# A fused attention, SoLU and Mish kernel: its prologue cut into finer steps, with a second probability buffer

## The chip, the cores and the metric

The kernel runs on one core of one Trainium2 chip. Its engines are TensorE (PE in the profile: matmuls, and PEld for its weight loads), VectorE (DVE), ScalarE (ACT), GpSimd (POOL) and SyncE (SP, which issues nearly all DMAs). The metric is the device time of one execution in microseconds.

## The reference

Attention over 4 batches, 8 heads, 576 tokens and 64 numbers a head, with a mask by blocks of 64; then a SoLU layer with a layer norm, then a Mish layer, both on 2304 tokens of 512 numbers:

```python
scores = np.where(block_i >= block_j, q @ k.T / 8, -1e9)      # per batch and head
attn = softmax(scores);  x = (attn @ v)                       # -> 2304 x 512
h = x @ w_in;  solu = h * softmax(h)                          # 1024 wide
x = ((solu - mu) / np.sqrt(var + 1e-6) * g_ln) @ w_out        # moe_*
h = x @ w_in;  g = h * np.tanh(softplus(h))                   # 2048 wide, moe2_*
out = g @ w_out
```

Everything is float32. The kernel splits each operand of a matmul into two float16 halves (hi and lo) and adds three products (hi hi, lo hi, hi lo), so each operand needs a cast on ScalarE (`..._high`) and a subtraction on VectorE (`..._low`).

## The kernel before

**Work.** Attention is cut into 20 tiles (five of up to 128 queries for each batch, heads in four pairs) and these into 60 units: tile 0 takes four pairs at once, tile 1 two, the others one. A unit goes through `score` (TensorE, L741 and L752), `max` (VectorE, L923), `exp` (ScalarE, L1100), `invert` (L930, L932), `high` and `low` (the halves of the probabilities, L1114 and L949; for tile 0 also `scale`), `turn` (SP, a DMA transpose of the halves, L622) and `value` (TensorE, L780). `x_high` and `x_low` (L956) split a finished tile's output.

The 2304 tokens make 9 groups of two tiles of 128. A group goes through `solu_in` (TensorE, L801; four steps for each tile: two halves of the 1024 columns, two halves of the sum), a chain of small steps on VectorE and ScalarE (`h1_max`, `softmax_exp`, `weigh`, `squares`, `variance`, `root`), `norm_ln` (L1011), `ln_high` (L1168), `ln_low` (L1016), `turn_ln` (SP, a DMA transpose, L630), `solu_out` (L814), `x2_high`, `x2_low` (L1020), then 16 steps `mish_in` (L832), each pair of them with `mish`, `g_high`, `g_low` (L1029), and 16 steps `mish_out` (L851) with a copy and a store.

All weights are loaded once, in 24 pieces of 512 KB, and split: 20 pieces by ScalarE (`w_high`, L1130) and VectorE (`w_low`, L968), four by GpSimd. `k` is split by VectorE (`k_first`, `k_split`, L881 and L883), `v` by GpSimd, `q` by ScalarE and VectorE (`q_high`, `q_low`; for the last tile of a batch L902, `d_lo`).

**Order.** Each engine runs its steps in the order of the numbers in the table `TIMES`: `PLAN` sorts all steps by their number, and each engine's program picks its own kinds from it. So a step that waits holds up all that stands behind it on its engine. Semaphores alone tie the engines together. Where the order leaves TensorE without work, `warm` steps (L858) run transposes of an identity matrix (`WARM` gives how many); their results are not used. Group 0 is round -1 in the code (`r < 0`); its steps stand in the prologue, before any other matmul work is ready.

**Buffers around the change.** The scores of every unit lie in PSUM banks 0 and 1; a unit's `score` waits until all exponentials of the one before are done. The exponentials go to one buffer, `prob`, and wait until the unit before has split its probabilities:

```python
wait(pe, exp_done, EXPS[u])                       # score(u)
act.wait_ge(p_lo_done, HALVINGS[u - 1] + last)    # exps(u)
```

Tile sums lie in bank 3, those of tile 1 in bank 6. Before the sorted list, SP issues the first loads in a fixed order: first keys and queries, first values, weight pieces 0 to 4, the second queries, the gain `g_ln`, `k` and `v` of the first pairs.

Of the kernel before, what the change touches and what calls it, by code (L numbers as in the profile page):

```python
# [12 lines left out]
F32 = mybir.dt.float32  # L13
# [5 lines left out]
P = 128  # L19
# [112 lines left out]

def q_parts(a):

    return a + 1 + (a + 1) // 5
# [31 lines left out]
def o_bank(a):  # L167
    return BC if a == 1 else O_BANK


def o_before(a):
    return a - 2 if a <= 2 else a - 1


# [8 lines left out]
HALVES_OF_TILES = [(r, t, half) for r, t in TILES_OF_GROUPS for half in range(2)]  # L183
# [4 lines left out]
SCALINGS = [(u, i) for u in N_ALL if at_once(u) for i in range(2)]  # L188

WARM = (28, 45, 21, 8, 21, 10, 14, 7, 18, 28, 38,)
# [13 lines left out]
    "x_high": [(a,) for a in N_TILES],  # L206
    "x_low": [(a,) for a in N_TILES],
# [3 lines left out]
    "q_low": [(a,) for a in N_TILES if a >= 1],  # L211
    "k_first": [(0,), (1,)],
    "v_first": [(0,), (1,)],
    "load_k": [(n,) for n in N_PAIRS if n >= 2],
    "load_v": [(n,) for n in N_PAIRS if n >= 1],
# [3 lines left out]
    "load_w": [(piece,) for piece in N_PIECES if piece >= 5],  # L219
# [3 lines left out]
    "solu_in": [(r, t, half, j) for r, t, half in HALVES_OF_TILES for j in range(2)],  # L223
# [6 lines left out]
    "norm_ln": TILES_OF_GROUPS,  # L230
    "ln_high": TILES_OF_GROUPS,
    "ln_low": TILES_OF_GROUPS,
    "turn_ln": TILES_OF_GROUPS,
    "solu_out": [(r, c, part) for r in ROUNDS for part in range(2) for c in range(DMC)],
# [15 lines left out]
        "warm": (150, 744, 1355, 1697, 1889, 2867, 3075, 3848, 4007, 4300, 4705),  # L250
        "score": (739, 1351, 1693, 2822, 3352, 4039, 4737, 5254, 5684, 6294, 6834, 7493, 9838, 10559, 11475, 12261,
# [3 lines left out]
        "max": (828, 1452, 1780, 2933, 3437, 4111, 4988, 5340, 5842, 6507, 6947, 7819, 10151, 10727, 11615, 12696,  # L255
# [3 lines left out]
        "exp": (873, 902, 931, 960, 988, 1023, 1057, 1091, 1510, 1550, 1589, 1634, 2093, 2133, 2172, 2217, 3054,  # L259
# [9 lines left out]
        "invert": (1139, 1702, 2316, 3220, 4083, 4961, 5304, 5814, 6193, 6859, 8476, 9742, 10926, 11587, 12194,  # L269
# [15 lines left out]
        "low": (1339, 1372, 1887, 2032, 2065, 2104, 2515, 2547, 2580, 2619, 3737, 3896, 4358, 4404, 5075, 5120,  # L285
# [7 lines left out]
        "turn": (1447, 2157, 2672, 3963, 4470, 5187, 5566, 6094, 6847, 8454, 9309, 10938, 11210, 11962, 12812,  # L293
# [3 lines left out]
        "value": (1868, 2882, 3084, 4332, 5330, 5556, 6773, 8363, 8431, 9693, 9761, 11420, 12206, 12867, 13540,  # L297
# [971 lines left out]
```

## Time and profile before

| | |
|---|---|
| median of 3 runs | 706.24 us (703.76 to 706.91) |
| the profiled execution | 706.21 us |
| its span, first to last instruction | 704.4 us |
| TensorE busy | 687.5 us (98%) |
| VectorE busy | 385.3 us (55%) |
| ScalarE busy | 383.2 us (54%) |
| DMA | 68.12 MB, mean 97 GB/s |
| mean granted TensorE clock | 0.993 of full speed |

Busy time is the time in which an engine had an instruction running, and the shares are means over the whole span. TensorE's busy time also holds the `warm` transposes. In the timeline a row has the start, the duration, the engine, the line and the operation; square brackets give the engine's idle time before it and what ended it. An instruction's start can lie before the end of the one ahead of it, since they are pipelined.

### The profile page before, as it was taken

To read this page: it belongs to the slowest core of one execution; us is meant where nothing else is said; L and a number is where in the kernel's file an instruction comes from. 1 tells how busy PE (TensorE), PEld (TensorE's weight loads), DVE (VectorE), ACT (ScalarE), POOL (GpSimd) and SP (SyncE) were. 2 spreads that over 40 slices of the span, in tenths; PEclk is the share of its full clock that TensorE was granted. 3 is DMA by queue.
4 is the path that set the end of the run, shared out by engine and by line. 5 is a ranking of instruction groups with operands and counts; after the bars stand their busy time and mean duration, and the time that the engine had idled before them with its cause. 6 is when DMAs were issued, how large, how long until landed. Compare 5 with 4: busy or idle time off the path is not lost.

```text
span 704.4 us, 15428 instructions
## 1 busy us (share of the span) xinstructions
PE 687.5 (98%) x6478; PEld 465.1 (66%) x6478; DVE 385.3 (55%) x784; ACT 383.2 (54%) x800; POOL 66.9 (9%) x90
## 2 busy tenths in 40 slices
PE   8898899999999999999999999999999999999998
PEld 7675684478547864786478646774588457845873
DVE  5989887773575437722763386627552763251110
ACT  6786855565566446444655475656564654451321
POOL 3200055320000000320000000220000000000000
PEclk9998999999999999999999999999999999999999
DMA  8979952893056504830372049520850185003000
GB/s 297 210 177 242 254 146 88 169 179 83 2 71 133 108 3 82 173 81 1 58 154 60 1 91 191 109 50 6 143 93 1 31 149 107 1 1 76 16 1 31
DMA packets 157366, 68.12 MB, mean 97 GB/s; under 512 B 143728, under 2 KB 146288, under 8 KB 157296
## 3 DMA queue, kind: packets, MB, share of 16 engines
q1 hardware_dynamic: 157296, 67.13, 44.7%
q8 instruction: 51, 0.84, 0.5%
q14 instruction: 19, 0.16, 0.1%
HBM read 26.74 MB, written 4.72 MB: 45 GB/s over the span
## 4 chain that ended last, share of the span: by engine, by line
PE 84%; DMA 6%; DVE 5%; ACT 2%; issue 1%; SPq 1%; POOL 0%; ACTq 0%; DVEq 0%
PE banks L832 26%; PE banks L851 24%; PE banks L801 13%; PE banks L814 11%; PE banks L780 5%; PE banks L752 3%; DMA pT<-halves 3%; PE banks L741 2%; DMA w_raw<-w 1%; DVE halves L949 1%; DMA v_raw<-vb 1%; DVE nmax L923 1%; DVE WL L968 1%; ACT prob L1100 1%; ACT halves L1114 0%
## 5 line engine op out<-in xcount | busy, mean ns | idle before, releaser
L832 PE MATMUL banks<-x2T_hi,WH 128*128 128x256 f16 x576 | 157.7, 274 | 0.5 <-DVE x2T_lo L1020 0.3
L832 PE MATMUL banks<-x2T_lo,WH 128*128 128x256 f16 x576 | 157.6, 274 | 0.0
L832 PE MATMUL banks<-x2T_hi,WL 128*128 128x256 f16 x576 | 157.5, 273 | 0.0
L1029 DVE SCALAR_TENSOR_TENSOR gT_lo<-gbuf,gT_hi 128x512 f16<-128x512 f32 x72 | 50.9, 718 | 116.0 <-ACT gT_hi L1186 115.9
L851 PE MATMUL banks<-WH,gT_hi 128*128 128x512 f16 x288 | 109.3, 380 | 0.0
L851 PE MATMUL banks<-WH,gT_lo 128*128 128x512 f16 x288 | 109.2, 379 | 0.0
L851 PE MATMUL banks<-WL,gT_hi 128*128 128x512 f16 x288 | 109.2, 379 | 0.0
L1100 ACT ACTIVATE prob<-banks,nmax 128x64 f32<-128x64 f32 (+8 forms) x144 | 74.8, 527 | 54.7 <-DVE nmax L923 32.0
L1179 ACT ACTIVATE gbuf<-banks 128x512 f32<-128x512 f32 x72 | 43.0, 597 | 101.7 <-PE banks L832 100.2
L814 PE MATMUL banks<-lnT,WH 128*128 128x256 f16 x576 | 97.2, 275 | 0.0
L949 DVE SCALAR_TENSOR_TENSOR halves<-prob,rinv,halves 128x320 f16<-128x320 f32 (+4 forms) x112 | 69.6, 644 | 22.9 <-ACT halves L1114 22.8
L814 PE MATMUL banks<-lnT,WL 128*128 128x256 f16 x288 | 79.1, 275 | 0.0
L1114 ACT ACTIVATE halves<-prob,rinv 128x320 f16<-128x320 f32 (+4 forms) x112 | 64.0, 607 | 27.4 <-DVE rinv L932 21.3
L923 DVE TENSOR_REDUCE nmax<-banks 128x1 f32<-128x320 f32 (+4 forms) x104 | 60.0, 612 | 24.4 <-PE banks L752 21.8
L832 PEld LDWEIGHTS banks<-x2T_hi,WH 128*128 128x128 f16 x576 | 56.5, 98 | 9.6 <-DVE x2T_lo L1020 1.6
L814 PEld LDWEIGHTS banks<-lnT,WH 128*128 128x128 f16 x576 | 54.8, 98 | 10.7 <-issue 2.9
L832 PEld LDWEIGHTS banks<-x2T_lo,WH 128*128 128x128 f16 x576 | 56.5, 98 | 7.2
L832 PEld LDWEIGHTS banks<-x2T_hi,WL 128*128 128x128 f16 x576 | 56.6, 98 | 6.7
L801 PE MATMUL banks<-WH,xTh 128*128 128x512 f16 (+1 forms) x160 | 54.8, 380 | 0.9 <-DVE xTl L956 0.9
L801 PE MATMUL banks<-WH,xTl 128*128 128x512 f16 (+1 forms) x160 | 54.6, 379 | 0.0
L801 PE MATMUL banks<-WL,xTh 128*128 128x512 f16 (+1 forms) x160 | 54.6, 379 | 0.0
L851 PEld LDWEIGHTS banks<-WH,gT_hi 128*128 128x128 f16 x288 | 28.2, 98 | 35.1 <-issue 4.8
(97 smaller groups left out, 992.3 us busy)
## 6 DMA issues: line engine op xcount, KB each, us to landing
w_raw<-w SPq DMA_DIRECT2D x12, 512.0 KB, 5.2
out<-osb SPq DMA_DIRECT2D x18, 256.0 KB, 2.7
q_raw<-q SPq DMA_DIRECT2D x16, 256.0 KB, 3.9
k_raw<-k SPq DMA_DIRECT2D x12, 288.0 KB, 3.4
v_raw<-va SPq DMA_DIRECT2D x12, 256.0 KB, 2.8
ln_raw<-w SPq DMA_DIRECT2D x6, 512.0 KB, 4.5
own_raw<-w SPq DMA_DIRECT2D x4, 512.0 KB, 4.6
solu<-w SPq DMA_DIRECT2D x2, 512.0 KB, 7.0
```

Source lines behind the costliest of these rows:

```text
L752: mm = pe.matmul(scores[BLOCK * c:BLOCK * (c + 1), at:at + width(blocks[i])], qq[rows, z, P * p + BLOCK * i:P * p + BLOCK * (i + 1)], kk[r ...
L780: mm = pe.matmul(banks[DH * h:DH * (h + 1), o_bank(a), nq * p:nq * (p + 1)], vv[:, p, c, cols], of, start=(c == 0 and term == 0), stop=(c ...
L801: mm = pe.matmul(h1_of(t)[lo:hi, half], (xTh, xTl)[a][:, c, col:col + hi - lo], w1i(b, c, half), start=(c == 0 and i == 0), stop=(c == DMC ...
L814: mm = pe.matmul(banks[:, X2_BANK[c // 2], G * (c % 2):G * (c % 2 + 1)], w1o(b, j, c), lnT[:, a, j], start=(c % 2 == 0 and j == 0 and i == 0),
L832: mm = pe.matmul(banks[:, MI_BANK[n % 2], G * j:G * (j + 1)], w2i(b, c, m), (x2T_hi, x2T_lo)[a][:, c], start=(c == 0 and i == 0), stop=(c ...
L851: mm = pe.matmul(banks[:, MO_BANK[i]], (gT_hi, gT_lo)[a][:, m, P * i:P * (i + 1)], w2o(b, m), start=(m == 0 and term == 0), stop=(m == F2C ...
L923: dve.tensor_reduce(nmax[:, u % 2, m * i:m * (i + 1)], scores[:, at:at + m * width(blk)].rearrange("r (m n) -> r m n", m=m), AX_X, ALU.max ...
L949: dve.scalar_tensor_tensor(out=halves[:, z, all_columns(u) + at:all_columns(u) + at + n], in0=prob[:, s_place(u, i, j):s_place(u, i, j) + ...
L1029: dve.scalar_tensor_tensor(out=gT_lo[:, 2 * n:2 * n + 2].rearrange("r c n -> r (c n)"), in0=gbuf[:, n % 2], scalar=S_G, in1=gT_hi[:, 2 * n ...
L1100: act.activation(prob[:, at:at + width(blk)], scores[:, at:at + width(blk)], ACT.Exp, bias=nmax[:, u % 2, of:of + 1], scale=1.0, accum_out ...
L1114: act.activation(halves[:, z, at:at + n], prob[:, s_place(u, i, j):s_place(u, i, j) + n], ACT.Copy, scale=rinv[:, z, of:of + 1]).then_inc( ...
L1179: act.activation(gbuf[:, n % 2], banks[:, MI_BANK[n % 2]], ACT.Mish, scale=1.0 / H2_SCALE).then_inc(mish_done, 1)
```

## The change

All of it concerns the prologue (batch 0 and group 0), but the numbers of `TIMES` are new for all steps.

- `prob` has two buffers, one for even and one for odd units; `exps(u)` waits for the `low` steps of unit u - 2.
- The scores of unit 1 go to banks 4 and 5; `score(1)` no longer waits for unit 0's exponentials.
- The sums of all tiles lie in bank 3. Tile 1's output is split into halves and cast by two pairs at a time (`x_parts`).
- The hi halves of the first keys are made by ScalarE (`k_high`) instead of VectorE. ScalarE issues two of the first loads; of SP's fixed list two loads are left, and all others stand in the sorted list.
- Group 0, tile 0: `solu_in` takes the two products with the hi weights for both halves first, then the product with the lo weights.
- Group 0: `norm_ln`, `ln_high`, `ln_low` and `turn_ln` work on 512 of the 1024 columns at a time (four transposes instead of two), and `solu_out` on one tile of 128 tokens at a time (192 matmuls of 128 columns instead of 96 of 256).
- `WARM` has 209 transposes instead of 238.
- In the new order `q_low` (4), number 7412 before, has 6593 and stands three VectorE steps behind `x2_low` (-1,1); `score` (11), 7493 before, has 9193 and stands behind all `mish_in` of group 0 (it stood among them).

```diff
+def x_parts(a):
+    return 2 if a == 1 else 1
+def ln_parts(r):
+    return (0, 1) if r < 0 else (2,)
+def ln_columns(h):
+    return slice(0, 2) if h == 2 else slice(h, h + 1)
 def o_bank(a):
-    return BC if a == 1 else O_BANK
+    return O_BANK
-WARM = (28, 45, 21, 8, 21, 10, 14, 7, 18, 28, 38,)
+WARM = (33, 20, 58, 13, 8, 37, 23, 17,)
...
-        prob = sb("prob", [P, 1024], F32)
+        prob = sb("prob", [P, 2, 1024], F32)
-            lnT = tensor(stage, "lnT", [P, 2, F1C, G], F16)
+            lnT = tensor(stage, "lnT", [P, 2, 2, F1C // 2, G], F16)
+        def scores_of(u):
+            bank = BA if u == 1 else S_BANK
+            return banks[:, bank:bank + 2].rearrange("r a n -> r (a n)")
+        def exps_of_scores(u):
+            return EXPS[0 if u <= 1 else 1 if u == 2 else u]
...
-            def turn_ln(r, t):
-                sp.wait_ge(ln_lo, TPG * (r + 1) + t + 1)
+            def turn_ln(r, t, h):
+                at = ln_columns(h)
+                sp.wait_ge(ln_lo, ln_count(r, t, h))
...
             load_first(0, kf, 0, k_first_in)
-            load_q(0)
-            load_first(0, kf, 1, k_first_in)
-            load_first(1, vf, 0, v_first_in)
-            load_w(0)
-            load_first(1, vf, 1, v_first_in)
-            load_w(1)
             load_q(1)
-            load_w(2)
-            load_w(3)
-            sp.dma_start(gsc[:], g_ln).then_inc(g_in, 16)
-            load_w(4)
-            load_k(0)
-            load_v(0)
-            load_k(1)
...
-                wait(pe, exp_done, EXPS[u])
+                wait(pe, exp_done, exps_of_scores(u))
+                scores = scores_of(u)
...
+                if r < 0 and t == 0:
+                    terms = [(c, i) for i in ((0, 1), (2,))[j] for c in range(DMC)]
+                else:
+                    terms = [(c, i) for c in (2 * j, 2 * j + 1) for i in range(3)]
...
-            def solu_out(r, c, part):
+            def solu_out(r, c, part, t):
+                tokens = slice(P * t, P * (t + 1)) if r < 0 else slice(0, G)
                 if r < 0 and c == 0:
+                    pe.wait_ge(ln_turned[part], 16 * (t + 1))
                     pe.wait_ge(w_lo_done, w_parts(N_W1I + 2 * part + 1))
...
+            def k_high(j):
+                pairs = slice(2 * j, 2 * j + 2)
+                act.wait_ge(k_first_in[j], 16)
+                act.activation(k_hi[:, pairs, 0:FIRST_KEYS], k_first_raw[:, pairs], ACT.Copy, scale=S_Q).then_inc(k_hi_done, 1)
...
-                if u and j == 0 and (tile < 4 or i == 0):
-                    by_block = tile < 4 and place(u - 1)[1] < 4
-                    last = [k + 1 for k, (block, _) in enumerate(halvings_of(u - 1)) if block == i or not by_block][-1]
-                    act.wait_ge(p_lo_done, HALVINGS[u - 1] + last)
+                if u >= 2 and i == 0 and j == 0:
+                    act.wait_ge(p_lo_done, HALVINGS[u - 1])
...
+            act.dma_start(q_raw[:, 0, 0:PAIRS * P], q[0, :, 0:PAIRS * P]).then_inc(q_in[0], 16)
+            act.dma_start(solu[:, 0, 512:1024], kf[1]).then_inc(k_first_in[1], 16)
             act.preload_act_table_set(EXP_SET)
+            k_high(0)
             q_high(0)
```

## Rows read from the trace of the kernel before

**Rows 1.** The page, parts 1 and 5: busy us, share; filler transposes.
```profile
PE 687.5 (98%) x6478; PEld 465.1 (66%) x6478; DVE 385.3 (55%) x784; ACT 383.2 (54%) x800; POOL 66.9 (9%) x90
...
L858 PE MATMUL banks<-ident 128*128 128x128 f32 x238 | 29.8, 285 | 1.5 <-POOL ident L710 1.5
```

**Rows 2.** Busy time in stretches: stretch, length, busy time of each engine.
```profile
7.91:75.60 67.69, 60.84 (x642) 45.69 (x642) 58.76 (x122) 51.27 (x122) 10.67 (x17) 0.95 0.91 232
...
100.00:704.00 604.00, 598.70 (x5547) 395.75 (x5545) 300.85 (x628) 310.68 (x646) 48.52 (x63) 1.00 0.38 75
```

**Rows 3.** TensorE's waits from 0 to 100 us: total, times, longest.
```profile
PE banks L752 <- ACT prob L1100: 3.1, 2, 2.9
PE banks L741 <- DVE d_lo L902: 2.3, 1, 2.3
```

**Rows 4.** Stretches: PE, PEld, DVE, ACT, POOL, then granted clock, DMA, GB/s.
```profile
57.00:60.00 3.00, 3.00 (x33) 1.73 (x34) 2.12 (x6) 2.01 (x3) 0.00 (x0) 0.50 1.06 214
60.00:62.00 2.00, 2.00 (x11) 1.27 (x9) 2.00 (x5) 1.40 (x4) 0.20 (x1) 0.50 0.74 208
62.00:64.00 2.00, 2.00 (x32) 1.22 (x30) 1.62 (x5) 1.03 (x2) 0.00 (x0) 0.71 0.95 203
...
82.00:84.00 2.00, 0.60 (x2) 0.26 (x3) 1.94 (x4) 1.97 (x4) 0.00 (x0) 0.91 0.90 361
84.00:86.00 2.00, 2.00 (x12) 1.29 (x11) 2.00 (x3) 2.00 (x4) 0.00 (x0) 0.50 0.80 164
86.00:88.00 2.00, 2.00 (x16) 1.57 (x15) 2.00 (x3) 1.98 (x4) 0.00 (x0) 0.74 0.67 217
```

**Rows 5.** Timeline of TensorE: start of `mish_in`, the stall in it, 64-column matmuls.
```profile
75.65 0.28 PE L832 MATMUL banks<-x2T_hi,WH 128*128 128x256 f16 x1
...
80.80 0.27 PE L832 MATMUL banks<-x2T_hi,WL 128*128 128x256 f16 x1
83.39 0.42 PE L741 MATMUL banks<-k_hi,d_hi 128*128 128x512 f16 x1 [2.33 <-DVE d_lo L902]
...
109.22 0.19 PE L741 MATMUL banks<-k_hi,d_lo 128*128 128x64 f16 x1
109.25 0.19 PE L741 MATMUL banks<-k_lo,d_hi 128*128 128x64 f16 x1
```

**Rows 6.** Timeline of VectorE: first maximum, first inverse, the end of the prologue.
```profile
7.91 1.02 DVE L923 TENSOR_REDUCE nmax<-banks 128x4 f32<-128x256 f32 x2 [1.05 <-PE banks L752]
11.97 0.20 DVE L930 RECIPROCAL recip<-rsum 128x8 f32<-128x8 f32 x1 [3.04 <-ACT prob L1100]
...
72.58 1.22 DVE L968 SCALAR_TENSOR_TENSOR WL<-w_raw,WH 128x1024 f16<-128x1024 f32 x1
73.72 0.68 DVE L1020 SCALAR_TENSOR_TENSOR x2T_lo<-banks,x2T_hi 128x512 f16<-128x512 f32 x1
74.32 0.15 DVE L930 RECIPROCAL recip<-rsum 128x2 f32<-128x2 f32 x1
74.50 0.17 DVE L932 TENSOR_SCALAR rinv<-recip 128x2 f32<-128x2 f32 x1
74.91 0.69 DVE L1020 SCALAR_TENSOR_TENSOR x2T_lo<-banks,x2T_hi 128x512 f16<-128x512 f32 x1 [0.23 <-ACT x2T_hi L1172]
...
82.48 0.86 DVE L902 TENSOR_TENSOR d_lo<-q_raw,d_hi 64x256 f16<-64x256 f32 x2
```

**Rows 7.** Timeline of SP: issues of transposes, the duration is the queue's.
```profile
53.89 3.02 SPq L630 DMA_TRANSPOSE lnT<-ln_split  x1
...
66.81 6.04 SPq L622 DMA_TRANSPOSE pT<-halves  x1
```

**Rows 8.** Timeline of ScalarE: a weight piece's hi half.
```profile
77.29 1.06 ACT L1130 ACTIVATE WH<-w_raw 128x1024 f16<-128x1024 f32 x1 [2.42 <-DMA w_raw<-w]
```

**Rows 9.** The transposes' tiles to 80 us, `lnT` and `pT`: issue to landing.
```profile
DMA to landing us min/median/max: 4.7/4.8/4.9
...
DMA to landing us min/median/max: 3.8/4.8/8.2
```

More of the change, by code:

```diff
@@ L167, in o_bank @@
 def o_bank(a):
-    return BC if a == 1 else O_BANK
+    return O_BANK
 def o_before(a):
-    return a - 2 if a <= 2 else a - 1
+    return a - 1
+X_BEFORE = before([x_parts(a) for a in range(5 * BATCH)])
 N_MI = F2C // 2
@@ L188 @@
 SCALINGS = [(u, i) for u in N_ALL if at_once(u) for i in range(2)]
-WARM = (28, 45, 21, 8, 21, 10, 14, 7, 18, 28, 38,)
+X_PARTS = [(a, s) for a in N_TILES for s in range(x_parts(a))]
+LN_PARTS = [(r, t, h) for r, t in TILES_OF_GROUPS for h in ln_parts(r)]
+WARM = (33, 20, 58, 13, 8, 37, 23, 17,)
 STEPS = {
@@ L205 @@
     "value": [(u,) for u in N_ALL],
-    "x_high": [(a,) for a in N_TILES],
-    "x_low": [(a,) for a in N_TILES],
+    "x_high": X_PARTS,
+    "x_low": X_PARTS,
     "load_q": [(a,) for a in N_TILES if a >= 2],
@@ L218 @@
     "g_scale": [()],
-    "load_w": [(piece,) for piece in N_PIECES if piece >= 5],
+    "load_w": [(piece,) for piece in N_PIECES],
     "w_high": [(piece,) for piece in SPLIT_BY_ACT_DVE],
@@ L222 @@
     "w2_split": [(piece,) for piece in SPLIT_BY_POOL],
-    "solu_in": [(r, t, half, j) for r, t, half in HALVES_OF_TILES for j in range(2)],
+    "solu_in": [(r, t, half, j) for r, t in TILES_OF_GROUPS
+                for half, j in (((0, 0), (0, 1), (1, 0), (1, 1)) if r >= 0 else ((0, 0), (1, 0), (0, 1), (1, 1)))],
     "h1_max": TILES_OF_GROUPS,
@@ L229 @@
     "root": TILES_OF_GROUPS,
[L230 to L234, printed above, removed]
+    "norm_ln": LN_PARTS,
+    "ln_high": LN_PARTS,
+    "ln_low": LN_PARTS,
+    "turn_ln": LN_PARTS,
+    "solu_out": [(r, c, part, t) for r in ROUNDS for t in ((0, 1) if r < 0 else (2,)) for part in range(2) for c in range(DMC)],
     "x2_high": PAIRS_OF_CHUNKS,
@@ new lines @@
+        40766, 42741, 44161),
+        "q_first": (551,),
+        "q_high": (556, 1220, 1317, 3561, 7047, 11873, 12637, 13858, 14283, 19911, 25841, 26603, 32593, 32715,
+        39576, 41990, 42289, 46930, 47335),
+        "q_low": (621, 1762, 2868, 6593, 7845, 12433, 12703, 14732, 14792, 20104, 26170, 26742, 33759, 34345, 40323,
+        42056, 44086, 47028, 47837),
+        "k_high": (608,),
+        "k_first": (490, 681),
+        "load_vf": (262, 454),
+        "load_g": (214,),
+        "v_first": (759, 1027),
@@ new lines @@
+        "ln_high": (4300, 4352, 4977, 5319, 10419, 11585, 17594, 18648, 25571, 26300, 32195, 32903, 39239, 40329,
+        46680, 47396, 54296, 55323, 61100, 61835),
+        "ln_low": (4480, 4540, 5076, 5454, 10964, 11701, 17882, 18756, 25740, 26408, 32323, 33045, 39367, 40437,
+        46809, 47724, 54425, 55432, 61221, 61943),
+        "turn_ln": (4554, 4696, 5150, 5528, 11092, 11829, 18018, 18884, 25868, 26536, 32451, 33318, 39495, 40565,
+        46937, 47851, 54553, 55656, 61349, 62071),
@@ L404 @@
+        62272, 62924, 67261, 68298),
 }
@@ L786, in solu_in @@
                 tile = TPG * (r + 1) + t
-                if half == 0 and j == 0:
-                    pe.wait_ge(x_lo_done, x_needed(tile))
+                if r >= 0 and half == 0 and j == 0:
+                    pe.wait_ge(x_lo_done, X_BEFORE[x_needed(tile)])
+                if r < 0 and half == 0 and not (t == 0 and j):
+                    pe.wait_ge(x_lo_done, X_BEFORE[tile] + t * j + 1)
                 if r < 0 and t == 0:
-                    pe.wait_ge(w_lo_done, w_parts(2 * half + j))
+                    if half == 0 and j == 0:
+                        pe.wait_ge(exp_done, EXPS[2])
+                    pe.wait_ge((w_hi_done, w_lo_done)[j], w_parts(2 * half + 1))
                 if j == 0:
@@ L804, in solu_in @@
+                for c, i in terms:
+                    a, b = TERMS[i]
+                    for lo, hi, col in parts:
+                        mm = pe.matmul(h1_of(t)[lo:hi, half], (xTh, xTl)[a][:, c, col:col + hi - lo], w1i(b, c, half),
+                                       start=((c, i) == (0, 0)), stop=((c, i) == (DMC - 1, 2)),
+                                       skip_group_check=len(parts) > 1)
                 if half and j:
                     mm.then_inc(h1_done, 1)
-            def solu_out(r, c, part):
-                if part == 0 and c == 0:
-                    pe.wait_ge(ln_turned, 16 * TPG * (r + 2))
+            def solu_out(r, c, part, t):
+                tokens = slice(P * t, P * (t + 1)) if r < 0 else slice(0, G)
@@ L810, in solu_out @@
                 if r < 0 and c == 0:
+                    pe.wait_ge(ln_turned[part], 16 * (t + 1))
                     pe.wait_ge(w_lo_done, w_parts(N_W1I + 2 * part + 1))
-                for j in range(4 * part, 4 * part + 4):
+                elif r >= 0 and part == 0 and c == 0:
+                    pe.wait_ge(ln_turned[1], 16 * TPG * (r + 2))
+                if r < 0 and t == 0 and part == 0 and c == 2:
+                    pe.wait_ge(a_done, TPG)
+                out_of = banks[:, X2_BANK[c // 2], G * (c % 2):G * (c % 2 + 1)][:, tokens]
@@ L813, in solu_out @@
+                for j in range(4):
                     for i, (a, b) in enumerate(TERMS):
-                        mm = pe.matmul(banks[:, X2_BANK[c // 2], G * (c % 2):G * (c % 2 + 1)], w1o(b, j, c),
-                                       lnT[:, a, j], start=(c % 2 == 0 and j == 0 and i == 0),
-                                       stop=(j == F1C - 1 and i == 2), skip_group_check=True)
-                if c % 2 and part:
+                        mm = pe.matmul(out_of, w1o(b, 4 * part + j, c), lnT[:, part, a, j, tokens],
+                                       start=(c % 2 == 0 and part == 0 and j == 0 and i == 0 and t != 1),
+                                       stop=(part == 1 and j == 3 and i == 2), skip_group_check=True)
@@ L818, in solu_out @@
+                if c % 2 and part and t:
                     mm.then_inc(x2_done, 1)
@@ L1001, in variance, with norm_ln, factors_ln @@
                                          op0=ALU.mult, op1=ALU.add).then_inc(small, 1)
-            def norm_ln(r, t):
+            def norm_ln(r, t, h):
                 tile = TPG * (r + 1) + t
                 st = stat[:, t]
+                if h != 1:
+                    factors_ln(tile, st)
+                rows = solu[:, t].rearrange("r (h n) -> r h n", h=2)[:, ln_columns(h)]
+                dve.tensor_scalar(rows, rows, st[:, 4:5], st[:, 13:14], ALU.add, ALU.mult).then_inc(ln_done, 1)
+            def factors_ln(tile, st):
                 dve.wait_ge(r_done, tile + 1)
@@ L1136, in softmax_exp @@
                 act.wait_ge(nmax_done, tile + 1)
-                wait(act, ln_lo, tile - TPG + 1)
+                wait(act, ln_lo, ln_count(r - 1, t) if r >= 0 else 0)
                 if r < 0:
```

229 lines of the change are left out of this document (113 added, 116 removed), and 165 rows, old and new, of the table TIMES.

## The prediction

> **What bounds the kernel now.** I read the page's engine shares first: TensorE is busy 98% of the span [rows 1]. The stretches say where the rest is [rows 2]: between 100 and 704 us TensorE is busy 598.7 of 604, so nothing but matmuls counts there and the change leaves their number alone. What can be won lies ahead of 100 us. There TensorE's busy time is padded: 238 filler transposes on the identity, 29.8 us in the page [rows 1], hold the place of work that is not ready. Fewer of them (209) win nothing by themselves; they are a sign of where work is missing.
>
> What makes it late: from the first row maximum (7.91) to the end of the second `x2_low` (75.60), after which the first `mish_in` starts (75.65) [rows 5, 6], VectorE is busy 58.76 of 67.69 us [rows 2]. VectorE's queue is the chain. It stands still 67.69 - 58.76 = 8.93 us, and the largest hole by far is 3.04 us at 11.97, where it waits for ScalarE's exponentials of the very first unit [rows 6]. Before 7.91 loads set the pace.
>
> TensorE's waits ahead of 100 us [rows 3] show the one stall that still costs after `mish_in` has begun: 2.33 us for `d_lo` at 83.39 [rows 5]. Behind it the granted clock is at the lower level, 0.50 in 84 to 86 and 0.74 in 86 to 88, with 0.91 in 82 to 84 [rows 4]. 0.50 is the lower of its two levels, 1.2 instead of 2.4 GHz; these are 0.36 + 2.00 + 1.04 = 3.4 us at half rate, 1.7 us lost. The wait of 2.9 us for `prob` that ended at 57 was followed by 3.0 + 2.0 + 1.2 = 6.2 us at that level [rows 3, 4], but it cost little: TensorE had to wait for split weights afterwards anyway.
>
> **The change, part by part.** The sum is made against 706.21 us, the profiled execution, which is the median (706.24) within 0.03.
>
> *Work that VectorE loses or postpones ahead of 75.60.* I counted the steps of VectorE's list up to and with `x2_low` (-1,1), in both orders. Missing in the new one: `q_low` (1), now ahead of the first maximum, where VectorE waits for loads (a 512-column pass: 73.72 to 74.32, 0.60); the two `low` of unit 8 (448 and 512 columns, priced at 0.60 each); `invert` (9) (0.35, from 74.32 to the end of its second instruction at 74.67); `w_low` (11) (1.14, 72.58 to 73.72) [rows 6]. Together 3.29 us. The two `k_hi` passes that go to ScalarE also lie ahead of 7.91 and pay for `q_low` (1); I leave the start at 7.91 and allow half a microsecond either way.
>
> *Work that the finer steps add.* Five more VectorE instructions: two in `norm_ln`, two in `ln_low`, one in `x_low`. A 1024-column pass steps in 1.14 us and a 512-column pass in 0.60 [rows 6], so cutting one costs 2 x 0.60 - 1.14 = 0.06; five cost 0.3. The Trainium skill (VectorE: DVE Perf Modes, The TRN2 errata) gives a tensor add (N + 151)/0.96 ns and asks for large tiles; that is 0.16 us a cut, 0.8 in all, and the sum would be 0.5 us worse. The durations agree with it (1.22 for 1024 columns); but the next instruction starts before the former's end, so the step counts and I keep 0.3.
>
> New work from 7.91 on: 58.76 - 3.29 + 0.30 = 55.77 us.
>
> *Holes.* Unit 1's scores go into two spare banks and come before unit 0's exponentials have run, and `k_split` (0) is moved there as well; row maximum and split (about 2 us) can fill the 3.04 us hole. The second `prob` buffer lets a unit's exponentials run without the preceding unit's `low`; what TensorE waited for that (2.9 us) lay ahead of the split weights it needed anyway, so I price it at nothing beyond the holes. Holes left: 8.93 if nothing fills, 5.89 if the large one goes, none at best. End of `x2_low`: 7.91 + 55.77 + 8.93 = 72.6; with 5.89, 69.6; with none, 63.7. The new order has less in reserve for a late load, so I take the middle of the first two, 71.1: **4.5 us earlier** (bounds 3.0 and 11.9).
>
> *The transposed halves.* The last normalised half of tile 1 must be transposed, multiplied and cast before `x2_low`. Between its `ln_low` and the end of `x2_low` VectorE's list has two inverses (0.7), four `low` (2.4), three `w_low` (3.4), one maximum (1.2), two `x2_low` (1.2): 8.9 us. The path beside it: landing 4.8 [rows 9], 48 matmuls of 128 columns, two casts of 512 columns (0.6 each) and the last `x2_low` (0.6). A 64-column matmul with 128x128 weights steps in 0.03 us (109.22 to 109.25) [rows 5], so weight loads don't hold a 128-column one; half of the 256-column step (75.65 to 80.80 for 47 steps, 0.110) is 0.055, 2.6 us for 48. Path: 9.2 us, as long as VectorE's list. So 192 short matmuls instead of 96 long ones cost nothing, but the transposes now have no slack. Cover gone, each microsecond of theirs is a microsecond of the end. A full one took SP 3.02 us to issue, and one behind five loads 6.04 [rows 7]; the halves lie between 1.3 and 3.0 each. I take half, which leaves SP's total as it was.
>
> *The first loads.* ScalarE's queue issues q(0) and kf(1) ahead of its table load, when it has no data to work on, so SP's list starts with fewer; SP's further loads stand in due-time order among `turn` and `turn_ln`, and v(0), k(0) come earlier. `turn` (0) gets more q, k and v loads ahead of it. What waits for it, `value` (0), x tile 0 and at last `h1_max` (-1,0), stands later in VectorE's list too, behind `w_low` (4) instead of (3); GpSimd's list keeps its v splits in their order. I price this at nothing; not covered, it is a hole, and within the bounds above.
>
> *After `mish_in` has started.* `q_low` (4), the `d_lo` pass, is now three VectorE steps behind `x2_low`, and `score` (11), which waits for it, is behind the whole of `mish_in`. So the stall of 2.33 us and its 1.70 us of half clock go: 4.03. What is late next: the postponed work returns in front of `x_low` (2) and `g_low` (0), for which `value` (7) and `mish_out` (0,0,0) wait after seven `mish_in`. VectorE's list there: six `w_low` (6.8), `d_lo` (0.86) [rows 6], one maximum (1.2), `x_low` (0.6), `g_low` (0.6): 10.1 us. TensorE's: 84 matmuls at 0.110, 9.2 us, and one value step under 1 us: 10.0. In the old run ScalarE's split waited 2.42 us for a weight load at that place [rows 8], since SP was held by a transpose until 72.85 [rows 7]. With about 2 us of that again, TensorE stalls 2.1. Bounds 0 and 2.1 with another half-clock stretch of 1.7. I take 2.1: **1.9 us won** (bounds 4.0 and 0.2).
>
> *Behind 100 us* nothing is priced: TensorE is full there [rows 2], and the remaining matmuls at the start of `mish_in` are the same in both orders (scores 0 to 10, values 0 to 6 done).
>
> Sum: 706.2 - 4.5 - 1.9 = **699.8 us**.
>
> **The rivals.**
> *A: the gain is given back.* VectorE's work is only put off; near 90% full it falls behind `mish_in`, and TensorE waits as often as before (place: `value` (7), `mish_out` (0,0,0), later `g_low`). For it: VectorE is the chain, and the list behind `x2_low` gets longer by the 2.8 us put off. Against: from 100 us on VectorE is half idle (300.85 of 604) [rows 2], so what is late is caught up there. It gives the lower bound of the first gain and none of the second, 706.2 - 3.0 = 703.2, up to 706 if the holes grow as well. That the second buffer frees nothing, since scores beyond unit 2 still share one pair of banks, ends here too.
> *B: all holes close.* Waits that the old order made (for scores and for `prob`) go with the buffers, and nothing stalls behind: 69.6 for `x2_low` and 4.0 for `d_lo`: 6.0 + 4.0 = 10.0, 696.2 us, and 694 with some more holes closed.
> *C: slower, by SP's transposes.* Four in place of two, with no slack. If each half costs SP what a full one did (two more, 6.0 us) and lands in 8.2 instead of 4.8 [rows 9], the last half comes 9.4 us late: `mish_in` starts at 71.1 + 9.4 = 80.5, 4.9 us later than before. TensorE then stands for far longer than 2.3 us and runs 6.2 us at the lower level, as behind 57 [rows 4], 3.1 us lost. With the 4.0 for `d_lo` still won: 706.2 + 4.9 + 3.1 - 4.0 = 710.2. It decides from a delay of some 5.4 us on, where 4.5 + 4.0 won are eaten by it and by the lower level. Against: both full ones landed in 4.7 to 4.9 us [rows 9], and no train of five loads is issued just ahead of the last half.
>
> **How the numbers follow.** Forecast 0.55 (its own range 697 to 702.7), A 0.21, B 0.14, C 0.10. No change and change part at 0.5%, 3.5 us: 702.7 and 709.8. Faster: 0.55 + 0.14 = 0.69; a tenth of C's chance lies under 709.8, so slower 0.09 and same 0.22. The range leaves out C, the upper end of A and the lowest of B: 695 to 705.
>
> **What would show it.** Right: no hole of 3 us on VectorE near 12 us; the first `mish_in` between 69 and 72; no wait of TensorE for `d_lo`; at most 2 us of waits between there and 100. Wrong: `mish_in` near 75 with VectorE as full as before (A); a wait of SP or a long transpose right before the last `solu_out` (C); granted clock at 0.50 inside `mish_in`; waits of TensorE behind 100 us above the 5.3 of before.

## The result

The changed kernel takes 698.24 us (median of 4 runs, 697.14 to 700.79); the kernel before took 706.58 us in the same series (703.76 to 708.58). The ratio is 0.9889, with a 95% interval of 0.9862 to 0.9916: 8.3 us faster. The prediction said 699.8 us, between 695 and 705. The profiled execution took 697.27 us, with a span of 695.5 us; the one before took 706.21 us, with a span of 704.4 us.

Of the 8.9 us between the spans, 75.65 - 68.55 = 7.1 us lie ahead of the first `mish_in`, for which 4.5 were predicted, and 1.8 us behind it, for which 1.9 were predicted. So the sum came out near the mark, but its first term was too small by more than a third. The runs show that the reason given for that term was wrong.

### The profile page after: what moved, and what is told of

Read it like the earlier page. It is cut to its first block, busy times and chain, and to the rows that moved or that the text cites. A ratio compares the mean times of both kernels' runs of the same rounds, so it can differ in the third digit from the quotient of the medians.

```text
span 695.5 us, 15533 instructions
## 1 busy us (share of the span) xinstructions
PE 679.3 (98%) x6545; PEld 461.1 (66%) x6545; DVE 384.0 (55%) x787; ACT 379.8 (55%) x805; POOL 67.2 (10%) x90
## 4 chain that ended last, share of the span: by engine, by line
PE 78%; DVE 8%; DMA 7%; SPq 3%; ACT 2%; issue 1%; ACTq 0%; DVEq 0%
PE banks L889 25%; PE banks L908 21%; PE banks L853 11%; PE banks L871 11%; DMA pT<-halves 5%; PE banks L824 4%; PE banks L794 3%; DVE halves L1007 2%; SPq L671 2%; DVE nmax L981 1%; PE banks L783 1%; PE banks L915 1%; DMA own_raw<-w 1%; ACT halves L1180 1%; DMA lnT<-ln_split 1%
## 5 line engine op out<-in xcount | busy, mean ns | idle before, releaser
L1092 DVE SCALAR_TENSOR_TENSOR gT_lo<-gbuf,gT_hi 128x512 f16<-128x512 f32 x72 | 53.9, 761 | 93.3 <-ACT gT_hi L1251 93.3
L871 PE MATMUL banks<-lnT,WH 128*128 128x256 f16 (+1 forms) x640 | 96.2, 262 | 0.1
L871 PE MATMUL banks<-lnT,WL 128*128 128x256 f16 (+1 forms) x320 | 80.6, 262 | 0.0
L1180 ACT ACTIVATE halves<-prob,rinv 128x320 f16<-128x320 f32 (+4 forms) x112 | 65.1, 607 | 28.3 <-DVE rinv L990 15.5
L1007 DVE SCALAR_TENSOR_TENSOR halves<-prob,rinv,halves 128x320 f16<-128x320 f32 (+4 forms) x112 | 67.2, 625 | 18.7 <-ACT halves L1180 18.0
L871 PEld LDWEIGHTS banks<-lnT,WH 128*128 128x128 f16 x640 | 58.6, 98 | 9.3 <-issue 1.4
L908 PEld LDWEIGHTS banks<-WL,gT_hi 128*128 128x128 f16 x288 | 28.2, 98 | 34.0
```

The lines of the kernel that those rows point to most:

```text
L871: mm = pe.matmul(out_of, w1o(b, 4 * part + j, c), lnT[:, part, a, j, tokens], start=(c % 2 == 0 and part == 0 and j == 0 and i == 0 and t ...
L908: mm = pe.matmul(banks[:, MO_BANK[i]], (gT_hi, gT_lo)[a][:, m, P * i:P * (i + 1)], w2o(b, m), start=(m == 0 and term == 0), stop=(m == F2C ...
L1007: dve.scalar_tensor_tensor(out=halves[:, z, all_columns(u) + at:all_columns(u) + at + n], in0=prob[:, z, s_place(u, i, j):s_place(u, i, j) ...
L1092: dve.scalar_tensor_tensor(out=gT_lo[:, 2 * n:2 * n + 2].rearrange("r c n -> r (c n)"), in0=gbuf[:, n % 2], scalar=S_G, in1=gT_hi[:, 2 * n ...
L1180: act.activation(halves[:, z, at:at + n], prob[:, z, s_place(u, i, j):s_place(u, i, j) + n], ACT.Copy, scale=rinv[:, z, of:of + 1]).then_i ...
```

## The profile after

Engine busy time from the page, to be held against [rows 1]:

```profile
PE 679.3 (98%) x6545; PEld 461.1 (66%) x6545; DVE 384.0 (55%) x787; ACT 379.8 (55%) x805; POOL 67.2 (10%) x90
```

Stretches, with columns as in [rows 2] and [rows 4]: from the first row maximum to the end of `x2_low`; from score(7) to the first `mish_in`; and the rest.

```profile
8.83:68.24 59.41, 54.04 (x694) 41.47 (x686) 56.45 (x122) 48.49 (x122) 10.23 (x16) 1.00 0.99 242
53.16:68.55 15.39, 15.32 (x277) 12.91 (x277) 14.57 (x28) 10.43 (x24) 0.41 (x2) 1.00 0.95 224
100.00:695.00 595.00, 588.74 (x5486) 390.19 (x5484) 297.53 (x627) 302.63 (x641) 43.25 (x57) 1.00 0.38 75
```

In the first stretch VectorE works 56.45 us and stands still 2.96 us, where it worked 58.76 and stood 8.93 before [rows 2]. In the second TensorE has no gap, at the full clock. Behind 100 us TensorE is as full as before: it stands still 595.00 - 588.74 = 6.3 us, against 604.00 - 598.70 = 5.3 [rows 2].

VectorE at the start and at the end of the prologue, as in [rows 6]:

```profile
8.83 1.02 DVE L981 TENSOR_REDUCE nmax<-banks 128x4 f32<-128x256 f32 x2 [1.05 <-PE banks L794]
9.77 0.45 DVE L938 TENSOR_SCALAR k_hi<-k_raw 128x320 f16<-128x320 f32 x1
10.25 0.79 DVE L940 SCALAR_TENSOR_TENSOR k_lo<-k_raw,k_hi 128x320 f16<-128x320 f32 x1
10.97 1.14 DVE L981 TENSOR_REDUCE nmax<-banks 128x2 f32<-128x384 f32 x2
...
12.22 0.20 DVE L988 RECIPROCAL recip<-rsum 128x8 f32<-128x8 f32 x1
...
66.95 1.29 DVE L1083 SCALAR_TENSOR_TENSOR x2T_lo<-banks,x2T_hi 128x512 f16<-128x512 f32 x2
68.16 2.35 DVE L1025 SCALAR_TENSOR_TENSOR WL<-w_raw,WH 128x1024 f16<-128x1024 f32 x2
```

The hole of 3.04 us ahead of the first inverse is filled by a split of `k` and unit 1's maximum, as predicted. The start is 0.92 us later.

TensorE's timeline, which answers to [rows 5]: the first and the last `solu_out`, the first `mish_in`, and the only wait that the list of waits names from there to 100 us.

```profile
53.93 0.28 PE L871 MATMUL banks<-lnT,WH 128*128 128x128 f16 x2
...
63.87 0.28 PE L871 MATMUL banks<-lnT,WH 128*128 128x128 f16 x2
...
66.50 0.22 PE L871 MATMUL banks<-lnT,WL 128*128 128x128 f16 x1
...
68.55 0.28 PE L889 MATMUL banks<-x2T_hi,WH 128*128 128x256 f16 x1
...
85.56 0.28 PE L889 MATMUL banks<-x2T_hi,WH 128*128 128x256 f16 x1 [1.54 <-ACT gbuf L1244]
```

No row has the `d_lo` wait any more. The row to look at is the first, though: `solu_out` starts at 53.93. In the kernel before it started at 59.51, behind score(7) and a step of `value`:

```profile
56.98 0.64 PE L752 MATMUL banks<-k_hi,q_hi 64*64 64x448 f16 x4 [2.90 <-ACT prob L1100]
...
59.51 0.61 PE L814 MATMUL banks<-lnT,WH 128*128 128x256 f16 x2
```

SP's transposes of the normalised rows, which answer to [rows 7]; tile 0's two halves are grouped in the first row.

```profile
49.03 3.23 SPq L680 DMA_TRANSPOSE lnT<-ln_split  x2
...
55.89 1.23 SPq L680 DMA_TRANSPOSE lnT<-ln_split  x1
...
59.72 1.23 SPq L680 DMA_TRANSPOSE lnT<-ln_split  x1
```

The last half leaves later than the last whole row did (59.72, against 53.89 in [rows 7]). Even so the product starts 5.6 us earlier: tile 0's halves are multiplied while tile 1's are still under way. The transposes weren't all that held it in the kernel before. There the second tile's row landed 4.9 us after its issue [rows 9], at 58.8, and TensorE came to the product 0.7 us later, from score(7), which had waited for `prob`. In the changed kernel score(7) starts at 53.16 instead of 56.98.

ScalarE's cast of weight piece 18, the successor of [rows 8] and the cause of the stall at 85.56:

```profile
81.89 1.06 ACT L1194 ACTIVATE WH<-own_raw 128x1024 f16<-128x1024 f32 x1 [1.37 <-DMA own_raw<-w]
```

## The experiments

The first theory was the prediction's: VectorE's queue is the chain to `mish_in`. Its rival was TensorE's wait of 2.9 us for `prob` and the 6.2 us at the lower clock behind it [rows 3, 4]. A third (ScalarE's waits for late weight loads) came up from the profiles when both of these had fallen, and a fourth (the finer steps of group 0) was tested in the same series as the third. The ratios below are to the kernel before, run on the same chip in the same series.

**The second buffer alone** in the kernel before:

```diff
-        prob = sb("prob", [P, 1024], F32)
+        prob = sb("prob", [P, 2, 1024], F32)     # and u % 2 where it is used
-                if u and j == 0 and (tile < 4 or i == 0):
...
+                if u >= 2 and i == 0 and j == 0:
+                    act.wait_ge(p_lo_done, HALVINGS[u - 1])
```

> The kernel before with the second probability buffer alone, its order as it was. VectorE's queue as the chain: TensorE's wait of 2.9 us for prob near 57 goes and the granted clock stays at 1.00 there, but the first mish_in starts between 74.5 and 75.7 (75.65 before) and the time is 705 to 706.6 us. The buffer as the cause: mish_in 2.5 to 3 us earlier and about 703.5 us.

Measured: 705.18 us, ratio 0.997 (0.9951 to 0.999), so about 2 us. The time is as the first expectation had it, but `mish_in` starts at 77.90, later than either had it, and the wait for `prob` hasn't gone. The profiled execution took 707.21 us, near the longest of the ten (707.5), and doesn't show where the 2 us lie; TensorE's two waits ahead of `solu_out`, the first of them for `prob`:

```profile
58.89 0.41 PE L752 MATMUL banks<-k_hi,q_hi 64*64 64x448 f16 x4 [2.36 <-ACT prob L1098]
...
61.78 0.61 PE L814 MATMUL banks<-lnT,WH 128*128 128x256 f16 x2 [1.42 <-DMA lnT<-ln_split]
```

**The `d_lo` edit alone** in the kernel before, by five numbers of the order:

```diff
 q_low(4) 7412 -> 6890; score(11) 7493 -> 9423; max(11) 7819 -> 9440
 k_split(4) 8059 -> 9960; load_k(6) 8196 -> 9990
```

> The kernel before with five numbers of its order changed: q_low (4) right behind x2_low (-1,1), score (11) behind all mish_in of group 0, and max (11), k_split (4) and load_k (6), which need that score, behind it. As the prediction's second term has it: mish_in starts at 75.65 as before, the stall of 2.33 us and the 3.4 us at half clock go, 4.0 us won, about 702.3 us. Given back: TensorE waits for g_low or x_low instead, since VectorE is full until 100 us, and the time is 705 us or more.

Measured: 708.56 us, ratio 1.0021 (0.9994 to 1.0047), no gain. The stall for `d_lo` is gone, and another stands in its place:

```profile
85.29 0.28 PE L832 MATMUL banks<-x2T_hi,WH 128*128 128x256 f16 x1 [1.91 <-ACT gbuf L1179]
```

Rival A holds for this edit by itself: the wait was given back.

**Unit 1's scores in the shared banks** in the changed kernel:

```diff
-            bank = BA if u == 1 else S_BANK
+            bank = S_BANK
-            return EXPS[0 if u <= 1 else 1 if u == 2 else u]
+            return EXPS[u]
```

> The changed kernel with the scores of unit 1 in the shared banks, behind unit 0's exponentials (the cast of the fourth queries goes behind unit 1's exponentials, or it would never run). If the early scores of unit 1 fill the hole: a hole of 1 to 2.5 us comes back on VectorE between 11 and 14 us, the second x2_low ends 1.5 to 2.5 us later than 68.24, the time is 699.7 to 700.7 us. If the chain takes it up: x2_low at most 0.5 us later, time as the changed kernel's 698.2.

Measured: 702.47 us, ratio 0.994 (0.9916 to 0.9964). Against 0.9889 that is 0.5%, some 3.6 us, more than either expectation, though the two intervals just meet (0.9916). The hole on VectorE is back, and the rows reach SP later: tile 0's by 2.6 us, tile 1's halves by 4.2 us each. `solu_out` starts at 58.09 and `mish_in` at 72.71, 4.2 us later as well.

```profile
13.80 1.16 DVE L981 TENSOR_REDUCE nmax<-banks 128x2 f32<-128x384 f32 x2 [2.63 <-PE banks L794]
```
```profile
51.60 2.62 SPq L680 DMA_TRANSPOSE lnT<-ln_split  x2
...
60.05 1.23 SPq L680 DMA_TRANSPOSE lnT<-ln_split  x1
...
63.88 1.23 SPq L680 DMA_TRANSPOSE lnT<-ln_split  x1
```

**All first loads on SP** in the changed kernel:

```diff
             load_first(0, kf, 0, k_first_in)
+            load_q(0)
+            load_first(0, kf, 1, k_first_in)
             load_q(1)
```

> The changed kernel with its first four loads on SP's queue again, in the order kf(0), q(0), kf(1), q(1), and none on ScalarE's. The first maximum came at 8.83 against 7.91 before. If loads from two queues share the engines and so the first keys come later: kf(0) lands near 3.5, the first maximum is at 8.2 or earlier, the chain and the time are 0.6 to 0.9 us shorter (697.4). If the queue of ScalarE only saves issue time: the first maximum is 0.4 us later and the time 0.4 us longer.

Measured: 699.08 us, ratio 0.9888 (0.984 to 0.9935). The first maximum comes at 9.98 instead of 8.83, yet `mish_in` starts at 69.03 instead of 68.55. A later start of 1.15 us is mostly caught up. Which queue issues the first loads makes no difference that these runs can tell, in line with the Trainium skill (DMA: Bandwidth & Descriptors, Issuing engines are not separate DMA queues), which puts the saving at the issuing time alone.

**TensorE's wait filled** in the kernel before, so that its clock doesn't fall:

```diff
-WARM = (28, 45, 21, 8, 21, 10, 14, 7, 18, 28, 38,)
+WARM = (28, 45, 21, 8, 21, 10, 14, 7, 18, 28, 38, 24)     # the new group stands at 5253, behind score(6)
```

> The kernel before with 24 more filler transposes on TensorE between score(6) and score(7), where it stood idle for 2.9 us waiting for `prob`; nothing else differs. If VectorE's queue up to x2_low sets the end of the prologue (the prediction's first term): the clock stays at 1.00 from 57 to 64 us where it was at half for some 6 us, yet the first mish_in matmul stays where the runs of the kernel before and of the d_lo edit have it (75.7 to 78.0 us) and the time stays at 706 to 707 us. If instead TensorE's half clock makes the prologue end late: mish_in some 3 us earlier (half of the 6.2 us at half clock), about 703.5 us.

Measured: 706.24 us against 705.46, ratio 1.001 (0.9997 to 1.0023). The clock holds, and nothing is won. `mish_in` starts at 74.14, between what the two expectations had, in an execution of 704.35 us, the shortest of the twelve. A stretch of 57 to 64 us, then two waits of TensorE:

```profile
57.00:64.00 7.00, 6.12 (x86) 4.75 (x84) 6.23 (x12) 4.91 (x10) 0.20 (x1) 1.00 1.17 209
```
```profile
74.14 0.28 PE L832 MATMUL banks<-x2T_hi,WH 128*128 128x256 f16 x1 [0.90 <-DVE x2T_lo L1020]
...
81.72 0.39 PE L741 MATMUL banks<-k_hi,d_hi 128*128 128x512 f16 x1 [2.16 <-DVE d_lo L902]
```

The rival falls: what TensorE no longer loses to its clock it waits for `lnT` (0.8 us ahead of the first `solu_out`), `x2_low` and others instead. The prediction's remark that those 6.2 us cost little was right, though not its reason: TensorE waited for no split weights there.

**Less work for VectorE**, in the kernel before and in the changed one. The lo halves of weight pieces 8 to 10 are left out but for 8 columns each, 3.4 us of passes that stand behind group 0's normalisation and ahead of `x2_low`:

```diff
+                    if piece in (8, 9, 10):
+                        hi = lo + 8                       # the rest is zeroed by GpSimd at the start
                     dve.scalar_tensor_tensor(out=WL[:, piece, lo:hi], ...
```

> The kernel before with the rounding remainders (lo halves) of weight pieces 8, 9 and 10 left out but for 8 columns of each, the rest set to zero by GpSimd at the start: about 3.4 us less of VectorE's work ahead of x2_low, and a part of the weight split is left out of the result; TensorE's instructions are the same. If VectorE's queue sets the end of the prologue: x2_low and mish_in up to 3.4 us earlier, about 703.3 us. If TensorE's wait for `prob` and its half clock set it: 1 us earlier at most, 705.5 to 706.5 us.

> The changed kernel with the same 3.4 us of VectorE's work left out (the lo halves of pieces 8 to 10 but for 8 columns of each). If VectorE's queue is still what ends last ahead of mish_in: up to 3.4 us earlier, about 695 us. If TensorE, without a gap from 43 us to mish_in, is the bound by now: 0.5 to 1 us at most, 697.5 to 698 us.

Measured: 704.58 us against 705.46, ratio 0.9994 (0.9978 to 1.0011); and 695.77 us, ratio 0.9872 (0.9851 to 0.9893), which the intervals don't separate from the 0.9889 of the changed kernel. So the first theory falls as well. VectorE's waits from 50 to 80 us, in the kernel before and in the same with less work:

```profile
DVE halves L949 <- ACT halves L1114: 2.0, 1, 2.0
DVE nmax L923 <- PE banks L752: 1.3, 2, 0.8
DVE x2T_lo L1020 <- ACT x2T_hi L1172: 0.2, 1, 0.2
```
```profile
DVE halves L950 <- ACT halves L1118: 3.9, 4, 1.5
DVE recip L931 <- ACT prob L1104: 0.8, 1, 0.8
DVE nmax L924 <- PE banks L753: 0.2, 1, 0.2
```

Where 3.4 us of work went out, waits for ScalarE came in: 4.7 us of them here against 2.2, while those for TensorE shrank from 1.3 to 0.2. `mish_in` starts at 74.69, 1.0 us earlier. A busy share of 87% (58.76 of 67.69 us in [rows 2]) is no proof that an engine is the chain. The Trainium skill (Perfetto Trace Analysis, Identifying the Most-Contended Engine) advises to optimise the engine with the highest occupancy first, with TensorE judged by other measures. By that rule it would be VectorE's turn in this stretch (58.76 us against ScalarE's 51.27 [rows 2]); here 3.4 us less of its work won nothing that the runs can tell.

**No filler** in the changed kernel (`WARM` all zero, 209 transposes fewer; the expectation's 213 is a miscount):

> The changed kernel with all eight groups of filler transposes empty (213 transposes fewer on TensorE). If filler only keeps the clock up and TensorE has room for it: the granted clock falls to half in parts of the prologue and mish_in comes 2 to 5 us later, 700 to 703 us. If filler holds up TensorE's own work, such as the group that runs from 51.15 to 53.16 us while exp(6) had ended at 51.85: up to 1.3 us faster, about 697 us.

Measured: 696.56 us, ratio 0.9884 (0.9865 to 0.9903): the same as with filler. The clock falls, and `mish_in` starts at 70.72, 2.2 us later, but behind it TensorE waits 0.4 us for `gbuf` instead of 1.54 and not at all for the `pT` that the changed kernel waits 1.6 us for.

```profile
40.00:50.00 10.00, 3.25 (x40) 1.61 (x40) 9.62 (x21) 9.40 (x20) 1.48 (x2) 0.69 0.94 222
50.00:57.00 7.00, 4.51 (x50) 3.33 (x47) 6.49 (x19) 6.49 (x17) 0.00 (x0) 0.50 0.69 160
```

Each expectation was met by half: the clock falls and `mish_in` comes later, as the first has it, but the time is near that of the second. The clock does need the filler; what its fall costs comes even with what TensorE no longer spends on filler.

**Weight casts moved back** in the kernel before, behind the work that they held up on ScalarE; and the same with less work for VectorE:

```diff
 w_high(10) 5673 -> 6200; w_high(13) 6832 -> 7110; w_high(14) 6982 -> 7195
```

> The kernel before with three casts of weight pieces moved back in ScalarE's order: w_high(10) from ahead of the `high` steps of unit 7 to behind the exponentials of unit 8, w_high(13) and w_high(14) to behind the `high` steps of unit 9. ScalarE stood 1.3 and 2.4 us (2.1 and 2.8 us in other executions) for the loads of pieces 10 and 13 with those `high` steps queued behind it. A third theory, that ScalarE's waits for late weight loads are the chain that took the place of VectorE's work and of the wait for `prob`: 2 to 4 us faster, 702 to 704 us. VectorE's queue alone: no change, 705 to 706 us, with longer waits of VectorE elsewhere. Several chains of about equal length: no change either, since the others are as they were.

> The kernel before with the same three casts moved back and, besides, the lo halves of weight pieces 8 to 10 left out but for 8 columns of each (3.4 us less of VectorE's work, a part of the weight split left out of the result). If VectorE's work and ScalarE's waits for weight loads are two chains of about equal length, each of which hides what is won on the other: 2 to 3.5 us faster than either alone, about 702.5 us. If a further chain (TensorE's wait for `prob`, the transposes of SP) is as long: less than 1 us, 704.5 to 705.5 us.

Measured: 704.37 us against 705.63, ratio 0.998 (0.9965 to 0.9995); and 704.88 us, ratio 0.9985 (0.9971 to 0.9999). That is 1.4 us, less than the 2 to 4 that the third theory wants, and with less work for VectorE besides no more, 1.1 us. The `mish_in` of the first starts at 75.50, as before. Behind it ScalarE waits 0.84 us for piece 13 in place of the 2.42 of [rows 8], and TensorE 0.55 us where the 2.33 of `d_lo` stood [rows 5], though nothing was done to `d_lo`:

```profile
77.10 1.06 ACT L1130 ACTIVATE WH<-w_raw 128x1024 f16<-128x1024 f32 x1 [0.84 <-DMA w_raw<-w]
```
```profile
81.47 0.38 PE L741 MATMUL banks<-k_hi,d_hi 128*128 128x512 f16 x1 [0.55 <-ACT prob L1100]
...
83.29 0.28 PE L832 MATMUL banks<-x2T_hi,WH 128*128 128x256 f16 x1 [0.93 <-ACT gbuf L1179]
```

In the second run no wait for `d_lo` is left either; TensorE waits 1.35 us for `prob` at that place. So the `d_lo` stall was an effect of that late weight load: ScalarE's `high` step of unit 9 stood behind the cast, VectorE's `low` behind that, and `d_lo` behind `low`.

**Whole rows and both tiles at once** in the changed kernel, the finer steps of group 0 undone; in the order each step keeps some of its numbers, `solu_out` those of tile 1:

```diff
 def ln_parts(r):
-    return (0, 1) if r < 0 else (2,)
+    return (2,)
...
-                tokens = slice(P * t, P * (t + 1)) if r < 0 else slice(0, G)
+                tokens = slice(0, G)
-                    pe.wait_ge(ln_turned[part], 16 * (t + 1))
+                    pe.wait_ge(ln_turned[1], 16 * TPG)
```

> The changed kernel with group 0's normalised rows whole again (two `norm_ln`, `ln_high`, `ln_low` and `turn_ln` instead of four of each) and `solu_out` for both tiles at once, 256 columns, behind the last transpose. If the finer steps carry a share of the gain: `solu_out` can't start until the second tile's transpose has landed, TensorE stands without work between 54 and 60 us, mish_in comes 2 to 4 us later, 700 to 702 us. If, as the prediction has it, the finer steps cost and win nothing by themselves: 698 to 698.8 us.

Measured: 704.43 us, ratio 0.9986 (0.9973 to 0.9999). With all the rest of the change in place, all but 1 us of the gain is gone: 0.9986 - 0.9889 is 0.97%, 6.9 us, more than either expectation. TensorE's rows, a stretch, and the issue of the second tile's row:

```profile
57.15 0.64 PE L785 MATMUL banks<-k_hi,q_hi 64*64 64x448 f16 x4 [3.33 <-ACT prob L1157]
...
61.49 0.61 PE L862 MATMUL banks<-lnT,WH 128*128 128x256 f16 x2 [2.84 <-DMA lnT<-ln_split]
...
77.03 0.28 PE L880 MATMUL banks<-x2T_hi,WH 128*128 128x256 f16 x1
```
```profile
57.00:66.00 9.00, 6.00 (x34) 3.62 (x35) 7.75 (x15) 4.67 (x11) 0.34 (x2) 0.50 0.84 175
```
```profile
57.10 1.99 SPq L671 DMA_TRANSPOSE lnT<-ln_split  x1
```

TensorE stands where it had tile 0's products before, then runs at half the clock, and `mish_in` starts 8.5 us later. Two reservations. The order of the other steps was left as it is, and it was laid out for the finer steps: the second tile's row is issued at 57.10, 3.2 us later than in the kernel before (53.89 in [rows 7]), so a part of the 6.9 us can be the order's. And half rows and single tiles were undone together; which of the two carries the gain isn't shown.

**Later casts of pieces 18 and 19, less filler** in the changed kernel:

```diff
 w_high(18) 7567 -> 7932; w_high(19) 7662 -> 7934; w_low(18) 7732 -> 7973; last filler 17 -> 5
```

> The changed kernel with the casts of weight pieces 18 and 19 (and the remainder of 18) moved back in the order, behind the first four `mish` steps, and with 12 filler transposes fewer in the last group. If ScalarE's wait of 1.4 us for the load of piece 18 is what made TensorE wait 1.54 us inside mish_in, and the filler delays score(7) by up to 1.3 us: 1.5 to 2.5 us faster than the changed kernel, about 696 us. If another chain stands right behind: less than 0.7 us, 697.5 to 698.3 us.

Measured: 696.47 us, ratio 0.9866 (0.9844 to 0.9887). The list of TensorE's waits is empty from 66 to 100 us, but the interval overlaps that of the changed kernel, and the profiled span is 695.2 against 695.5 us. That it beats the changed kernel isn't shown.

## Why the prediction was right, and where it was not

All profiles side by side show what the single theories missed. From one execution of each kernel: the start of the first `solu_out`, the start of the first `mish_in`, the time between the two, and what is left of the span (all in us).

| kernel | solu_out | mish_in | between | rest of span |
|---|---|---|---|---|
| before | 59.51 | 75.65 | 16.1 | 628.8 |
| second buffer alone | 61.78 | 77.90 | 16.1 | 627.5 |
| `d_lo` edit alone | 60.39 | 77.97 | 17.6 | 627.0 |
| wait filled | 58.55 | 74.14 | 15.6 | 628.4 |
| less VectorE work | 59.15 | 74.69 | 15.5 | 627.4 |
| casts moved back | 59.13 | 75.50 | 16.4 | 626.8 |
| casts and less work | 59.62 | 75.12 | 15.5 | 627.6 |
| changed, finer steps undone | 61.49 | 77.03 | 15.5 | 624.5 |
| changed, shared banks | 58.09 | 72.71 | 14.6 | 630.1 |
| **changed** | 53.93 | 68.55 | 14.6 | 627.0 |
| changed, loads on SP | 54.40 | 69.03 | 14.6 | 626.2 |
| changed, less VectorE work | 53.06 | 67.73 | 14.7 | 625.2 |
| changed, no filler | 54.90 | 70.72 | 15.8 | 623.8 |
| changed, later casts | 54.11 | 68.74 | 14.6 | 626.5 |

The start of `mish_in` follows the start of `solu_out` by 14.6 to 17.6 us throughout. Of the 7.1 us won ahead of `mish_in`, 5.6 lie in the earlier `solu_out` and 1.5 in the stretch between. In the changed kernel that stretch is TensorE's own list, without a gap, and less work for VectorE behind the normalisation left it as long (14.7). In every kernel with whole rows `solu_out` starts at 58.5 or later, after the second tile's transpose has landed: in five of the eight TensorE waited for it, in the other three it came to it from earlier work. In every one with halves and single tiles `solu_out` starts at 58.1 or earlier; with the shared banks the two groups nearly touch. The kernel before and its `d_lo` edit are alike up to `mish_in`, and yet lie 2.3 us apart there, so a single row proves little. The undone finer steps carry the argument, by their time and by the place of their stalls.

*Term 1, ahead of `mish_in`: 4.5 predicted, 7.1 measured.* VectorE's new work was counted to within 0.7 us (56.45 us, 55.77 predicted). The start was taken as 7.91 and came at 8.83. The mis-sized part is the holes: 7.4 us by the middle of the two bounds, 2.96 in the profile. The step that failed lies under it: "VectorE's queue is the chain". It made the finer steps a cost of 0.3 us with nothing to win, and so only the 3.04 us hole was left to be filled. The path through the transposes was worked out for the changed kernel (9.2 us: landing, 48 matmuls, casts) but not for the kernel before, where the same path has the landing and then 96 long matmuls among other work: 59.51 to 75.65. Set side by side, the two could have shown what is won. The runs put the finer steps in its place: 6.9 us are lost without them in this order.

*"192 short matmuls instead of 96 long ones cost nothing": right.* The last block steps from 63.87 to 66.50 in 47 steps of 0.056 us, against 0.055 predicted.

*What TensorE waited for `prob` "lay ahead of the split weights it needed anyway": right for the clock, not for the buffer.* Filling the wait won nothing. The second buffer alone won about 2 us, priced at nothing, and the early scores in spare banks some 3.6 us, about the 3.04 us hole that they fill; without them the rows of both tiles come 2.6 and 4.2 us later. The parts don't add up: 6.9 and 3.6 and 2 are more than the 8.3 of all; that they ease the same path is the likely reason, but not shown.

*Five more VectorE instructions at 0.06 each: borne out at one place.* The two 512-column `x2_low` passes from 66.95 step in (68.16 - 66.95) / 2 = 0.605 us. The estimate of 0.16 us for a cut from the Trainium skill's formula (VectorE: DVE Perf Modes, The TRN2 errata) doesn't show as a step here.

*The transposes have no slack: nearly right.* The last half is issued at 59.72 and lands 3.5 us later, at 63.2; its product starts at 63.87, at once behind score(8), so 0.7 us were left. Rival C didn't come about: the halves cost SP 1.23 to 1.95 us and landed in 3.1 to 4.6 us.

*Term 2, behind `mish_in`: 1.9 predicted, 1.8 measured.* The `d_lo` stall and its half clock are gone, and a stall of 1.54 us, not 2.1, stands at the place named, by the cause named, a late weight load on ScalarE. But the rest of the span varies from 623.8 to 630.1 us in the table, so agreement to 0.1 us is partly luck.

*The signs.* No hole of 3 us near 12 us, no wait for `d_lo` and 1.54 us of waits up to 100 us came as named. The first `mish_in`, at 68.55, came ahead of the 69 to 72 named. One sign of being wrong came too: TensorE stands 6.3 us behind 100 us, above the 5.3 of before; no run was made to find out why.

Rival A fell for the whole change and held for the `d_lo` edit alone; its 2.8 us of work put off are 2.7 by the prediction's own prices (1.20 + 0.35 + 1.14). B described VectorE's holes best, but not the stall.

Open: where the second buffer's 2 us lie, and whether the finer steps alone, put into the kernel before with an order of their own, would give most of the gain. That wasn't tried.

## What to carry to other kernels

A busy share near 90% doesn't make an engine the chain: take work off it and see whether the waits merely move. Look for the place from which the bound engine runs without a gap, and ask what lets it start there; here a product needed the transposes of both tiles, and taking rows by halves and the product by tiles let one tile's product cover the other's transposes. Work out a path that the change shortens in both kernels, and price a stall by what made it late: the one for `d_lo` moved when its own order was changed and went when weight casts were moved, with a shorter wait for `prob` in its place.

## What the runs showed of the hardware

Filler kept TensorE at 1.00 of its clock (2.4 GHz), and without it 50 to 57 us ran at 0.50 (1.2 GHz); yet the kernel without filler took no longer (0.9884 against 0.9889): `mish_in` starts 2.2 us later there, and the waits behind it are shorter by more than that. Behind waits of 3.33 and 2.84 us, with 1.5 us of work between, the clock was 0.50 from 57 to 66 us. A transpose of half a normalised row took SP 1.23 us at three places and 1.95 us right behind another; whole ones took 2.34 and 3.02 us in the kernel before, 3.52 and 1.99 us with the finer steps undone.
